# Sharing the last half's weight splits, moving gate columns, and testing for the end first

### What is the reference?

```python
def _attn_ref(r, k, v, w, u):                      # (4, 8, 768, 48)
    for t in range(S):
        cur = einsum('bhd,bhe->bhde', u * kt, vt)
        y[:, :, t] = einsum('bhd,bhde->bhe', rt, state + cur)
        state = wt[..., None] * state + einsum('bhd,bhe->bhde', kt, vt)

def _moe_ref(x, w_in, w_out, alpha):               # 3072 x 384, 384 x 2048, 2048 x 384
    h = x @ w_in
    return (maximum(h, 0) + alpha * minimum(h, 0)) @ w_out

def _moe2_ref(x, w_gate, w1, w2):                  # 8 experts, 384 x 1024 and 1024 x 384
    logits = x @ w_gate
    expert_idx = argmax(logits, axis=1)
    gate_w = softmax(logits)[chosen]
    for e in range(E):
        out[mask] = gate_w[mask, None] * (maximum(x[mask] @ w1[e], 0) @ w2[e])
```

### Which lines change?

In the last half, ScalarE writes the high half of a unit straight from the staged weights (one pass in place of two), and VectorE makes the low rest (a multiply and subtract), in place of GpSimd; both for the tiles 2 to 13. SyncE reads the second weights of experts 1 to 3 inside that half. The gate columns of the output weights' upper half come from 24 products within tile 3 of the first half, straight in their place, not from six wide products and eight transposes ahead of it; the weights come through other buffers, and VectorE's work in the first half has another order. The small scaled copy `pend` goes from VectorE to ScalarE. After slot 26, the test for the end stands ahead of the next slot's code on every engine, TensorE reads the offset of the second weights before the test, and the first slot's products go ahead of the second slot's transposes.

```diff
-        HI_AT, HI_AT_START, HI_AT_END = [0, 4, 6, 8, 9, 10, 12, 14], [11, 12, 13, 14], list(range(12))
-        LO_AT, LO_AT_START, LO_AT_END = [4, 5, 7, 8, 9, 10], [12, 13, 14, 15], list(range(1, 13))
+        HI_AT, HI_AT_START, HI_AT_END = [0, 4, 6, 8, 9, 10, 12, 14], [11, 12, 13, 14], list(range(2, 14))
+        LO_AT, LO_AT_START, LO_AT_END = [4, 5, 7, 8, 9, 10], [12, 13, 14, 15], list(range(2, 14))
...
-                sp.wait_ge(unit_lo, 2 * j + 2)
+                if 2 * j < FIRST_UNIT[-1]:
+                    sp.wait_ge(unit_lo, 2 * j + 2)
+                else:
+                    sp.wait_ge(end_unit_lo, 2 * j + 2 - FIRST_UNIT[-1])
...
             load_w2(0)
+            sp.wait_ge(khat_done, 6 * B)
+            sp.wait_ge(qt_done, 6 * B)
+            sp.wait_ge(vl_done, 6 * B)
+            sp.wait_ge(y_evac, UP + 6 * B)
             for j in range(FIRST_UNIT[2 * B - 1] // 2, 4 * NE - 1):
                 store_hu(j - 1)
                 load_hu(j + 1)
+                if j % 2 == 0:
+                    load_w2(1 + (j - FIRST_UNIT[2 * B - 1] // 2) // 2)
...
-            for e in range(1, 4):
-                load_w2(e)
...
+                        if end and f == 1:
+                            unit_low(unit - 1)
...
-                        if f in lows:
+                        if f in lows and not end:
                             unit_low(unit + lows.index(f))
...
+                if n >= FIRST_UNIT[-1]:
+                    act.activation(split[:, i, 0, s], stage[:, i, s], ACT.Copy, scale=W1S).then_inc(unit_hi, 1)
+                    return
                 act.activation(stage[:, i, s], stage[:, i, s], ACT.Copy, scale=W1S).then_inc(unit_scaled, 1)
...
+            def end_unit_low(n):
+                i, s = (n // 2) % 2, slice((n % 2) * PART, (n % 2 + 1) * PART)
+                dve.wait_ge(unit_hi, n + 1)
+                dve.scalar_tensor_tensor(out=split[:, i, 1, s], in0=stage[:, i, s], scalar=W1S, in1=split[:, i, 0, s],
+                                         op0=ALU.mult, op1=ALU.subtract).then_inc(end_unit_lo, 1)
...
+                    if end and f in LO_AT_END:
+                        end_unit_low(FIRST_UNIT[g] + LO_AT_END.index(f))
...
+            def late_gate_cols(tile):
+
+                pe.wait_ge(wide_in[1], 16)
+                wt = wide[1].rearrange("p (k f) -> p k f", k=KD)
+                for f in range(8):
+                    at = tile[:, RANK + NE * f:RANK + NE * (f + 1)]
+                    for k in range(KD):
+                        last = pe.matmul(at, wt[:, k, f * 128:(f + 1) * 128], wg_sb[:, k, :],
+                                         start=(k == 0), stop=(k == KD - 1))
                 last.then_inc(gc_turned, 1)
...
-                        if start and f == 1:
-                            inverses(nb, nh, 1, False)
-                            row_sums(nb, nh, 0)
-                            w_out_low(0, 1)
-                        if f == (3 if start else 1):
-                            inverses(nb, nh, 2, not start)
...
+                        if start and f == 3:
+                            row_sums(nb, nh, 0)
+                            inverses(nb, nh, 1, False)
+                        if start and f == 7:
+                            inverses(nb, nh, 2, False)
...
                     if start and f == 4:
-                        w_in_low(1, 0)
-                    if start and f == 6:
-                        w_out_low(1, 0)
-                        w_in_low(1, 1)
-                    if start and f == 9:
-                        w_out_low(1, 1)
+                        w_out_low(0, 1)
+                    if start and f in (5, 6):
+                        w_in_low(1, f - 5)
+                    if start and f in (9, 11):
+                        w_out_low(1, f // 11)
...
             def more(n):
+                off = second_at(n - 1)
                 if n == SLOTS:
-                    second(n - 1, second_at(n - 1))
+                    second(n - 1, off)
                     return
+                with pe.If(run == n):
+                    second(n - 1, off)
                 with pe.If(run > n):
-                    step(n)
+                    step(n, off)
                     more(n + 1)
-                with pe.If(run == n):
-                    second(n - 1, second_at(n - 1))
```

More of the change, by code:

```diff
@@ L235, in build @@
         vl_done = sem("vl_done")
-        wide_in = [sem(f"wide_in{i}") for i in range(4)]
+        wide_in = [sem(f"wide_in{i}") for i in range(5)]
         wide_free = [sem(f"wide_free{i}") for i in range(2)]
@@ L245, in build @@
         unit_lo = sem("unit_lo")
+        end_unit_lo = sem("end_unit_lo")
         odd_done = sem("odd_done")
@@ L402, in _ @@
             load_w(0, 1, 2)
-            sp.wait_ge(wide_free[0], 2)
-            sp.dma_start(wide[0], w_out[1]).then_inc(wide_in[0], 16)
+            sp.wait_ge(w_out_ready, 3)
+            sp.dma_start(wide[3], w_out[1]).then_inc(wide_in[3], 16)
             load_v(0, 1, 2)
@@ L411, in _ @@
             load_rk(1, 0, 0)
-            sp.wait_ge(wide_free[0], 4)
+            sp.wait_ge(gc_turned, 2)
+            sp.wait_ge(wide_free[0], 2)
             load_hu(0)
-            sp.wait_ge(wide_free[1], 2)
             load_hu(1)
@@ L606, in body @@
                     start, end = first and half == 0, last and half == 1
-                    lows, unit = LO_AT_END if end else LO_AT_START if start else LO_AT, FIRST_UNIT[g]
+                    lows, unit = LO_AT_START if start else LO_AT, FIRST_UNIT[g]
                     nb, nh = b + half, 1 - half
@@ L628, in body @@
                                 decayed_q(nb, nh, 2)
-                        if g >= 2 and f == (0 if end else 2):
+                        if g >= 2 and not end and f == 2:
                             unit_low(unit - 1)
@@ L684, in more @@
                     return
+                with pool.If(run == n):
+                    all_out(n)
                 with pool.If(run > n):
@@ L687, in more @@
                     more(n + 1)
-                with pool.If(run == n):
-                    all_out(n)
             more(MIN_RUN)
@@ L745, in exps, with gate_cols_high, gate_cols_copy @@
                 act.activation(ex[:, :, :], ex[:, :, :], ACT.Exp).then_inc(ex_done, 1)
-            def gate_cols_high():
-                act.wait_ge(gc_turned, 2)
-                act.activation(woh[:, :, DM:NW], b_gt[:, 0:128].rearrange("p (f n) -> p f n", n=NE), ACT.Copy,
+            def gate_cols_high(i, tile):
+                if i == 0:
+                    act.wait_ge(gc_turned, 1)
+                act.activation(woh[:, 8 * i:8 * i + 8, DM:NW], tile.rearrange("p (f n) -> p f n", n=NE), ACT.Copy,
                                scale=WOS).then_inc(hi_done, 1)
[L752 to L755, removed]
+            def gate_cols_copy(q):
+                act.wait_ge(gc_ready, q + 1)
                 act.activation(gcol[0:NE, q * 512:(q + 1) * 512], b_gc[0:NE, :], ACT.Copy).then_inc(gc_copied, 1)
             def w_in_high(i):
-                act.wait_ge(wide_in[i], 16 * (i + 1))
-                act.activation(first_w_in(i, wih), wide[i].rearrange("p (k n) -> p k n", k=KD), ACT.Copy, scale=WIS
+                at = (0, 4)[i]
+                act.wait_ge(wide_in[at], 16)
+                act.activation(first_w_in(i, wih), wide[at].rearrange("p (k n) -> p k n", k=KD), ACT.Copy, scale=WIS
                                ).then_inc(hi_done, 1)
             def w_out_high(i):
-                at = (3, 0)[i]
-                act.wait_ge(wide_in[at], 16 * (i + 1))
-                act.activation(woh[:, 8 * i:8 * i + 8, 0:DM], wide[at].rearrange("p (f n) -> p f n", n=DM),
+                act.wait_ge(wide_in[3], 16 * (i + 1))
+                act.activation(woh[:, 8 * i:8 * i + 8, 0:DM], wide[3].rearrange("p (f n) -> p f n", n=DM),
                                ACT.Copy, scale=WOS).then_inc(hi_done, 1)
@@ L806, in _ @@
             v_high(0, 0, 2)
-            gate_cols_copy(0, 0)
+            gate_cols_copy(0)
             w_in_high(0)
@@ L812, in _ @@
             turned_x(0, 0, 1, b_o[2])
-            gate_cols_copy(0, 1)
-            gate_cols_copy(1, 0)
+            w_out_high(0)
+            gate_cols_copy(1)
             turned_x(0, 0, 2, b_o[2])
[L816 to L820, removed]
+            gate_cols_high(0, b_gt[:, 0:8 * NE])
             def body(b, first, last):
@@ L837, in body @@
                             exps(g - 1)
-                        if start and f == 2:
+                        if start and f == 0:
+                            decayed_keys(0, 1, 0)
+                        if start and f == 1:
                             w_in_high(1)
-                        if start and f == 4:
-                            w_out_high(1)
+                            v_high(0, 1, 0)
                         if not end:
                             c = (f - 3) // 4
-                            if f == (3 if start else 1):
```

(106 more changed lines are left out.)

31 lines of the change are left out of this document (13 added, 18 removed).

### What does the profiler show before the change?

One profiled execution on the slowest core, in us unless ns is written; L12 is line 12 of the kernel. 1 busy time (PEld: TensorE's weight loads), 2 busy tenths in 40 slices (PEclk: granted clock), 3 DMA queues, 4 the chain that ended last, 5 costly groups with the idle time before them and its releaser, 6 DMA issues.

```text
span 842.5 us, 18053 instructions
## 1 busy us (share of the span) xinstructions
PE 761.5 (90%) x6901; PEld 528.5 (63%) x6901; DVE 452.7 (54%) x952; ACT 373.8 (44%) x723; POOL 421.9 (50%) x390
## 2 busy tenths in 40 slices
PE   5859899899999899999899996687999999999993
PEld 4426566566656566566566663346886787888881
DVE  7797748777757876857867513213332233333330
ACT  3455456566566566567556654431221122212120
POOL 7366377688688687677778664371010010111100
PEclk9999989999999999999999998889999999999997
DMA  9772346465455455456433553443999867767670
GB/s 349 290 272 68 141 164 216 129 225 174 144 209 186 150 193 187 142 199 201 158 131 110 172 233 129 137 160 106 399 401 351 328 211 255 228 242 238 233 254 34
DMA packets 42838, 171.61 MB, mean 204 GB/s; under 512 B 5214, under 2 KB 13152, under 8 KB 37120
## 3 DMA queue, kind: packets, MB, share of 16 engines
q1 hardware_dynamic: 30160, 108.18, 36.4%
q10 hardware_dynamic: 9072, 52.09, 17.5%
q0 software_dynamic: 3520, 10.17, 3.1%
HBM read 133.87 MB, written 37.33 MB: 203 GB/s over the span
## 4 chain that ended last, share of the span: by engine, by line
PE 56%; DMA 13%; DVE 8%; POOL 7%; issue 6%; ACT 3%; SPq 1%; ACTq 0%; POOLq 0%; DVEq 0%
DMA arena<-expert_split 8%; PE bank L1549 5%; PE bank L1550 5%; PE bank L1551 5%; PE bank L1537 5%; PE bank L1540 5%; PE bank L1538 5%; DMA arena<-w_exp_dram 3%; PE bank L1686 3%; PE bank L1687 3%; PE bank L1688 3%; PE bank L1665 3%; PE bank L1664 3%; PE bank L1666 3%; PE bank L1509 2%
## 5 line engine op out<-in xcount | busy, mean ns | idle before, releaser
L579 POOL TENSOR_TENSOR act_buf<-act_buf 128x384 f16<-128x384 f32 x128 | 123.7, 967 | 154.6 <-ACT act_buf L779 153.4
L1164 DVE SCALAR_TENSOR_TENSOR act_buf<-neg,slope,bank 128x384 f32<-128x384 f32 x128 | 78.0, 609 | 153.2 <-ACT neg L772 152.9
L1549 PE MATMUL bank<-arena,act_buf 128*128 128x392 f16 x384 | 131.2, 342 | 18.7 <-POOL act_buf L579 18.7
L668 POOL DMA_INDIRECT out_dram<-neg,dest x28 | 27.6, 985 | 227.2 <-DVE neg L1394 227.2
L1550 PE MATMUL bank<-arena,act_buf 128*128 128x392 f16 x384 | 131.2, 342 | 0.0
L1551 PE MATMUL bank<-arena,act_buf 128*128 128x392 f16 x384 | 130.8, 341 | 0.0
L1537 PE MATMUL bank<-xh,arena 128*128 128x384 f16 x384 | 127.1, 332 | 2.3 <-DVE act_buf L1164 2.0
L1538 PE MATMUL bank<-xl,arena 128*128 128x384 f16 x384 | 126.6, 330 | 0.0
L1664 PE MATMUL bank<-shared,arena 128*128 128x128 f16 x672 | 115.4, 220 | 0.0
L1665 PE MATMUL bank<-shared,arena 128*128 128x128 f16 x672 | 115.4, 220 | 0.0
L1666 PE MATMUL bank<-shared,arena 128*128 128x128 f16 x672 | 115.3, 220 | 0.0
(11 more groups left out here) (161 smaller groups left out, 1614.9 us busy)
## 6 DMA issues: line engine op xcount, KB each, us to landing
arena<-expert_split ACTq DMA_DIRECT2D x29, 1536.0 KB, 8.1
arena<-w_exp_dram SPq DMA_DIRECT2D x32, 768.0 KB, 6.1
expert_split<-arena SPq DMA_DIRECT2D x32, 768.0 KB, 4.3
arena<-expert_split SPq DMA_DIRECT2D x9, 1536.0 KB, 10.2
arena<-rk_in_dram SPq DMA_DIRECT2D x24, 512.0 KB, 5.8
arena<-rk_tok_dram SPq DMA_DIRECT2D x24, 384.0 KB, 3.9
arena<-w_dram SPq DMA_DIRECT2D x24, 256.0 KB, 6.1
shared<-route_rows ACTq DMA_DIRECT2D x31, 197.0 KB, 2.5
```

What stands on the lines that cost most here:

```text
L579: pool.tensor_tensor(gl[:, f % 4, :], gf[:, f % 4, :], gh[:, f % 4, :], ALU.subtract).then_inc(gl_done, 1)
L1549: pe.matmul(at, gh[:, f % 4, ts], woh[:, f, :], start=(f == 0), stop=False)
```

### How fast was the old version?

| | |
|---|---|
| median of 3 runs | 840.23 us (837.65 to 842.73) |
| profiled execution: time, span | 844.21 us, 842.5 us |
| mean granted TensorE clock | 0.961 |
| TensorE busy | 761.5 us (90%) |
| VectorE, ScalarE, GpSimd busy | 452.7, 373.8, 421.9 us |
| DMA read, written | 133.87 MB, 37.33 MB |

### What happened to the run time?

New time over old: 0.9579, so faster.

The changed kernel takes 804.35 us (median of 4, 802.98 to 805.7) against 839.14 us (median of 4, 837.65 to 842.73) before: a ratio of 0.9579, 95% interval 0.954 to 0.9618. The profiled execution has a span of 803.9 us against 842.5 us, and a mean granted clock of 0.976 against 0.961. TensorE is busy 749.6 us of it (93%), ScalarE 364.7, VectorE 460.4 and GpSimd 401.5.

A forecast was written before the change was run, and what follows sets the result against it. The prediction took the last half to be bound by a serial ring of expert-weight load, split and buffer-freeing store. Its terms summed as 840 - 20 - 6 - 5 - 3 = 806 us, range 792 to 822.

The forecast's parts named there:

- The last half is a serial ring of load, split and next load, and the change opens it: Last half: load, split and buffer-freeing store run serially; five rings at 11.4 us could fall to 6 us, 27 us less.
- The clock of the last half: Last half: TensorE busy 53.35 of 72 us at a granted clock of 0.86; no gain of its own was forecast.
- Sharing with VectorE and the single pass: Last half: one ScalarE pass dropped, subtraction given to VectorE, busy only 15.10 of 72 us; no size of its own.
- Three 1.5 MB loads in the same queue take back 7 us of 27: Last half: three second-weight loads now in the same queue; with stores and loads, about 20 us saved of 27.
- its slower case: Each 1.5 MB load delays the next half-unit some 8 us, other gains lost: about 845 us; chance of slower 0.02.
- 6 us, as the three 1.5 MB loads no longer stand in front of the token rows (7.12 us) nor beside the first slots' weights: Behind the last half: second-weight loads no longer precede the token rows or compete with first slots' weights, 6 us saved.
- 5 us from the end test and the offset: Kernel's end: TensorE waited 4.2 us for branches, then ran slower; testing first and reading the offset ahead saves 5 us.
- 3 us from the first half: First half: TensorE waited up to 9.1 us for VectorE's att_l; reordered VectorE work and 24 gate products save 3 us.

### Why was the prediction right, and where its terms were off?

The forecast was 806 us, and 804.35 us were measured. The sum was close, and partly by luck, as its terms erred in opposite directions: 20 + 6 + 5 + 3 us were forecast, and 26.5 + 2.2 + 6.7 + 3.1 us were measured between the two traces (38.6 us in all with 0.1 us behind the last output; the medians lie 34.8 us apart). The main cause is that in the last half the load of the next expert weights no longer waits behind the splits of the ones before.

*The last half is a serial ring of load, split and next load, and the change opens it.* Right, and it is the main cause: the last half fell from 70.8 to 44.3 us, 26.5 of the 38.6 us. What opens the ring is the order of the instructions. With nothing changed in the kernel before but the tiles at which the units are split and subtracted (2 to 13 for both, not 0 to 11 and 1 to 12), the last half fell to 48.1 us and the kernel took 820.6 us. The prediction spoke of loads that cannot overlap; in that kernel they still hardly do, but the next one goes out 0.05 to 2.3 us after a landing, where it went out 5.65 us after it. With VectorE's subtraction put two tiles behind the split in the changed kernel, the same work took 60.2 us, and the kernel 823.78 us. ScalarE goes through its instructions in order: when it stands for a load, it does not make the negative part of its next tile, and so an engine whose subtraction sits behind a tile that needs ScalarE cannot free the buffer of the next load. The Trainium skill, Perfetto Trace Analysis, Tensor Engine Instruction, says that the queues ahead of ScalarE, VectorE and GpSimd are strictly first in, first out; the trace agrees, as ScalarE's negative part never overtakes the split written ahead of it, even after a stand of 4.5 us.

*The clock of the last half.* The prediction gave the granted clock of 0.86 but priced the lower clock only at the kernel's end. Before, TensorE stood six times in the last half, up to 5.0 us each, and its 270 matmuls took 52.08 us; after, at 1.00, the same 270 took 43.30 us. So 8.8 of the 26.5 us are the clock, and 17.8 are waits (18.7 us before, 0.9 after). With 2.0 us in the slots and 2.3 us at the end, about 13 of the 38.6 us come from the clock.

*Sharing with VectorE and the single pass.* The prediction listed them beside the order without a size of their own. On top of the order they are small: from the order alone to the whole change the last half falls by 3.9 us, and with ScalarE's second pass back alone it took 45.9 us, 1.7 more. ScalarE has idle time in this half that hides most of the pass. Without the order, with the subtraction two tiles late, they and the later start gave 10.6 us.

*Three 1.5 MB loads in the same queue take back 7 us of 27.* This is the term that was mis-sized. They do delay the loads, by less than the 8 us each that the prediction gave them in its slower case: the longest load of 768 KB took 12.47 us with them in the half and 8.6 us with them behind it, the median 7.4 us in both. ScalarE stood 14.0 us for loads, yet TensorE waited 0.9 us. With these loads put behind the half it took 43.1 us, so they cost 1.2 us and not 7. Late loads did arrive, but the tiles in hand carried TensorE over: TensorE makes its hidden tiles three ahead of the outputs, and the units no longer start on the first tile. Once the next load no longer waits for the splits, ScalarE has only to catch up before TensorE has used the tiles in hand, and its 1.8 us a tile (0.48 + 0.52 + 0.84) against TensorE's 3.0 let it do so. This last step is read from the program's order and these durations; no run isolated it.

*6 us, as the three 1.5 MB loads no longer stand in front of the token rows (7.12 us) nor beside the first slots' weights.* This step failed in its first half. The loads never stood in front of the rows. The rows, and the first weights of the slots from the second on, come through ScalarE's queue and not through SyncE's, and SyncE held the second weights back until the rows of three slots had landed: that row load ended at 594.12 us (587.00 + 7.12), and the first of the 1.5 MB loads started behind it in the chain of waits of the kernel before:

```profile
594.24 8.59 DMA arena<-expert_split
```

Nor was the 7.12 us load what TensorE waited for at first: its first transposes began 14.1 us after the end of the last half before (586.35 - 572.26) and 14.3 us after it in the changed kernel (556.94 - 542.68). With the three loads put behind the half again, the first output came 33.3 us after the half, against 33.6 us with them early.

The net of the two stretches behind the last half is 2.2 us (250.2 before, 248.0 after): 4.8 us gained in the slots (2.8 us of waits for second weights and 2.0 us of lower clock), 2.5 us lost ahead of the first output. The loss was not forecast. It is the second slot's transposes, put behind the first slot's products: with them ahead again the stretch took 31.0 us as before, and the slots kept their 214.4 us. The 4.8 us do not hang on the earlier loads alone: with the loads late and the transposes behind, the slots also take 214.4 us. By these traces, one for each case, either the early loads or the later start of the slots is enough for TensorE not to wait for second weights; the change does both, and pays 2.5 us for the one that it did not need.

*5 us from the end test and the offset.* Right in mechanism, 6.7 us measured. With TensorE's test alone back behind the next slot's code, the last two outputs stood 6.95 us apart, against 3.9 after and 10.6 before. The rest is a shorter wait and a full clock: TensorE stood 4.2 us before and then ran its last 24 matmuls in 6.4 us, and after a stand of 2.9 us in 4.1 us. The two speeds are the two clocks, 1.2 and 2.4 GHz, and 0.32 and 0.16 us a matmul in the rows. The Trainium skill, TensorE: Matmul & The Clock Gate, What's actually happening, says that the array gets its half clock when it has been idle; the trace with the stand of 4.2 us agrees, and after the one of 2.9 us the clock stayed full. That the earlier read of the offset makes the wait 1.3 us shorter is not shown, as no run put it back alone.

*3 us from the first half.* 3.1 us measured in the traces compared. The 9.1 us wait of TensorE for att_l is gone and shorter ones, the longest 3.2 us, have come. How much of it is the reordering stays open: the end of the seventh half lies at 498.4, 502.5, 499.4, 500.4, 497.4 and 498.7 us in six profiles that have the new first half, and at 501.5 and 502.8 us in two that have the old one. The spread is as large as the term, and no run undid the first half alone.

### What carries over to other kernels?

When an engine waits in its own order for a load, look at which instruction frees the buffer of the next load, and whether it sits behind anything that the waiting engine must still do. Its position decides how soon the next transfer starts, and it can be worth more than the work taken off an engine. A transfer on the chain of waits, or an engine that stands for it, is not yet time lost: what counts is how much of it reaches the engine that sets the pace. And a wait of TensorE can cost more than its length, since matmuls behind it may run at the lower clock: here 8.8 us came on top of 18.7 us of waits in one half. Where a change does two things against the same wait, run them apart, since one of them may only cost.

### What did the runs show that was not expected?

TensorE stood 4.2 us and its next 24 matmuls took 6.4 us, at a granted clock of 0.63; after a stand of 2.9 us at the same place they took 4.1 us, at 1.00. A jump over the code of a slot that is not run showed as a stand of TensorE of 2.9 us, with the operand of the next products already read. A load of 768 KB took 5.6 to 6.1 us on the other chains shown here, and 12.47 us where it was issued 1.27 us after one of 1.5 MB (503.55 - 502.28); with the 1.5 MB loads out of that half the longest took 8.6 us.
